# Both experts of a pair in one step of a causal attention stage, scored in turn from the two halves of the array

### What does this kernel compute?

```python
x = moe_ref(attention(q, k, v))            # two earlier stages, untouched here
B, S, D = 4, 576, 512; E, Hd = 4, 64       # S is four tiles of 128 rows and one of 64
for e in range(E):
    q, k, v = x @ wq[e], x @ wk[e], x @ wv[e]
    scores = (q @ k.T) / sqrt(Hd)
    scores = where(causal, -1e9, scores)   # row i sees keys 0 to i
    a = exp(scores - scores.max(-1)); a /= a.sum(-1) + 1e-9
    ye = a @ v @ wo[e]
    out += (gate weight of e, if e is in the token's top 2) * ye
```

### Which lines change?

Each step now takes query tile `i` of both experts of pair `n`. For the four full tiles the three score matmuls alternate between the experts, each from its own 64 rows of the array into its own bank. The last query tile of both experts (64 rows each) becomes one 128-row tile: the queries of the two experts are kept side by side in `qeh`, `qel`, zero in the other expert's partitions, so one full-height matmul gives both. The mask is added by fp32r matmuls in place of bf16 ones. `LAG` goes: a tile is transposed in its own step, after the projection chunks of that step. `scales`, `turn_scales` and the two `expert_values` of the last pair come together in step `i == 0` of the next. There are four rotating banks for projections and transposes in place of three.

```diff
-DENSE = (6, 7, 3)
-LAG = 3
+DENSE = (2, 3, 6, 7)
+TPP = 2 * (ST - 1) + 1
...
+    for n in range(NPAIR):
+        b, odd = divmod(n, 2)
+        q = [("proj_qk", n + 1, c) for c in range(4)] if n + 1 < NPAIR else []
+        fill = [[], [], [], [], []]
+        if odd:
+            if b:
+                o = [("proj_out", b - 1, s) for s in range(ST)]
+                fill[0], fill[1], fill[2] = o[0:1], o[1:3], o[3:5]
+            if n + 1 < NPAIR:
+                x = [("split_x", b + 1, k) for k in range(MT)]
+                fill[0], fill[1] = fill[0] + x[0:2], fill[1] + x[2:4]
+            fill[3], fill[4] = q[0:2], q[2:4]
+            if not b:
+                fill[2], fill[3], fill[4] = q[0:1], q[1:2], q[2:4]
+        else:
+            v = [("proj_v", b, s) for s in range(ST)]
+            fill[0], fill[1], fill[2] = q[0:1], v[0:2], v[2:4]
+            fill[3] = v[4:5] + q[1:2]
+            fill[4] = [("compare", b), ("choose", b), ("weigh", b)] + q[2:4]
+        for i in range(ST):
+            steps.append(("expert_scores", n, i))
+            steps += fill[i]
+            if i == 0 and n:
+                steps += [("scales", n - 1), ("turn_scales", n - 1), ("expert_values", n - 1, 0),
+                          ("expert_values", n - 1, 1), ("normalize", n - 1)]
+            steps.append(("turn_p", n, i))
...
+            def expert_scores(n, i):
+                q = n % 2
+                if i == 0:
+                    pe.wait_ge(*drained["proj_qk", n, 3])
+                for e in tiles(i):
+                    bank_free(("tile", tile_at(n, i, e)))
+                if i < ST - 1:
+                    qc, kc = slice(i * P, (i + 1) * P), slice(0, width(i))
+                    for x, y, first in ((qh, kh, True), (qh, kl, False), (ql, kh, False)):
+                        for e in range(2):
+                            half = slice(64 * e, 64 * e + HD)
+                            mm(psum[:, e, kc], x[half, q, qc], y[half, q, kc], first, False)
+                    for e in range(2):
+                        mm(psum[:, e, qc], identR[:, :], causalR[:, :], False, True).then_inc(es_done, 1)
+                else:
+                    qeh_, qel_ = (x[:, q, :, :].rearrange("p e q -> p (e q)") for x in (qeh, qel))
+                    for z in range(2):
+                        kc = slice(z * HALF, (z + 1) * HALF)
+                        three(psum[:, z, 0:HALF], qeh_, qel_, kh[:, q, kc], kl[:, q, kc], True, z == 0)
+                    mm(psum[:, 1, HALF - LAST:HALF], identR[:, :], causalE[:, :], False, True
+                       ).then_inc(es_done, 1)
+
+            def turn_p(n, i):
+                for e in tiles(i):
+                    u = tile_at(n, i, e)
+                    pe.wait_ge(*drained["tile", u])
+                    bank_free(("turned", u))
+                    tb = bank["turned", u]
+                    for k in range(i + 1):
+                        kw = rows(k)
+                        if k == ST - 1:
+                            o = psum[0:kw, DENSE[(DENSE.index(tb) + 1) % len(DENSE)], 0:P]
+                        else:
+                            o = psum[:, tb, k * P:(k + 1) * P]
+                        done = pe.transpose(o, p_e[:, u % 4, k * P:k * P + kw], ident[:, :])
+                    done.then_inc(et_done, 1)
```

More of the change, by code:

```diff
@@ L62, in score_banks, with tile_at, tiles @@
     return (O0, O1) if n == 1 else (0, 1)
-def expert_banks(i):
-    return {0: (2,), 1: (0,), 2: (1,), 3: (2,), 4: (0, 1)}[i]
+def tile_at(n, i, e):
+    return TPP * n + 2 * i + (e if i < ST - 1 else 0)
+def tiles(i):
+    return range(2) if i < ST - 1 else range(1)
 def mix_steps(b):
@@ L161, in experts_order @@
     steps = [("consts3",)] + [("proj_qk", 0, c) for c in range(4)]
[L162 to L198, removed]
@@ L199, in experts_order @@
+    n = NPAIR - 1
+    steps += [("scales", n), ("turn_scales", n), ("expert_values", n, 0), ("expert_values", n, 1),
+              ("normalize", n)]
     return steps + [("proj_out", B - 1, s) for s in range(ST)]
@@ L256, in bank_turns @@
         if kind == "expert_scores":
[L257 to L261, removed]
-            take(step, DENSE[dense])
-            dense = (dense + 1) % 3
+            _, n, i = step
+            if i == ST - 1:
+                take(("tile", tile_at(n, i, 0)), 0, 1)
+            else:
+                for e in range(2):
+                    take(("tile", tile_at(n, i, e)), e)
+        elif kind == "expert_values" and step[2] == 0:
+            take(("A", step[1]), PA)
+            take(("B", step[1]), PB)
+        elif kind in ("proj_qk", "proj_v", "proj_out"):
+            take(step, DENSE[dense])
+            dense = (dense + 1) % len(DENSE)
+        elif kind == "turn_p":
+            _, n, i = step
+            if i == ST - 1:
+                take(("turned", tile_at(n, i, 0)), DENSE[dense], DENSE[(dense + 1) % len(DENSE)])
+            else:
+                for e in range(2):
+                    take(("turned", tile_at(n, i, e)), DENSE[(dense + e) % len(DENSE)])
+            dense = (dense + 2) % len(DENSE)
         elif kind == "turn_scales":
@@ L293, in bass_attention_mixer_moe @@
         base = -(-nc.sbuf_base // 32) * 32
-        (ident, ident16, causal16, causal, U), at_w1 = place(
+        (ident, identR, causalR, causalE, causal, U), at_w1 = place(
             base,
-            ("ident", [P, P], F32), ("ident16", [P, P], BF16), ("causal16", [P, P], BF16),
-            ("causal", [P, P], F32), ("U", [P, B, MT, S], F32))
+            ("ident", [P, P], F32), ("identR", [P, P], F32R), ("causalR", [P, P], F32R),
+            ("causalE", [P, LAST], F32R), ("causal", [P, P], F32), ("U", [P, B, MT, S], F32))
         (wc1h, wc1l), at_free = place(
@@ L336, in bass_attention_mixer_moe @@
         assert end_w <= at_free
-        (qh, ql, kh, kl, vph, vpl, pTh, pTl), end3 = place(
+        (qh, ql, kh, kl, qeh, qel, vph, vpl, pTh, pTl), end3 = place(
             at_h,
@@ L340, in bass_attention_mixer_moe @@
             ("kh", [P, 2, S], F32R), ("kl", [P, 2, S], F32R),
+            ("qeh", [P, 2, 2, LAST], F32R), ("qel", [P, 2, 2, LAST], F32R),
             ("vph", [P, ST, NE, P], F32R), ("vpl", [P, ST, NE, P], F32R),
@@ L453, in qk_chunk, with q_parts, q_place, tile_raw @@
                 slice(z * HALF, (z + 1) * HALF)
[L455 to L459, removed]
+        def q_parts(c):
+            if c == 0:
+                return [(slice(0, HALF), slice(0, P), None)]
+            cut = HALF - LAST
+            return [(slice(0, cut), slice(0, P), None)] + [
+                (slice(cut, HALF), slice(64 * e, 64 * e + 64), e) for e in range(2)]
+        def q_place(whole, last, n, c, part):
+            cols, half, e = part
+            if e is None:
+                return whole[half, n % 2, c * HALF + cols.start:c * HALF + cols.stop]
+            return last[half, n % 2, e, :]
+        def tile_raw(n, i, e):
+            if i == ST - 1:
+                return psum[:, 0:2, 0:HALF]
+            return psum[:, e, 0:width(i)]
         def v_halves(x, n, s):
@@ L468, in v_raw, with turned @@
                 "p (a c d) -> p a c d", c=2, d=HD)
[L470 to L480, removed]
+        def turned(n, i, e, t):
+            tb = bank["turned", tile_at(n, i, e)]
+            if i < ST - 1:
+                return [(psum[:, tb, 0:(i + 1) * P].rearrange("p (k q) -> p k q", q=P),
+                         t[:, e, 0:(ST - 1) * S].rearrange("p (k q) -> p k q", q=S)[
+                             :, 0:i + 1, i * P:(i + 1) * P])]
+            tb2 = DENSE[(DENSE.index(tb) + 1) % len(DENSE)]
+            return [(psum[:, tb, :].rearrange("p (k e q) -> p e k q", e=2, q=LAST),
+                     t[:, :, 0:(ST - 1) * S].rearrange("p e (k q) -> p e k q", q=S)[
+                         :, :, :, i * P:S]),
+                    (psum[0:LAST, tb2, 0:P].rearrange("p (e q) -> p e q", e=2),
+                     t[0:LAST, :, (ST - 1) * S:PT_COLS])]
         def scale_rows(part):
@@ L773, in proj_v @@
                 done.then_inc(pv_done, 1)
[L775 to L779, removed]
-                    pe.wait_ge(*drained["proj_qk", n, 3])
[L781 to L805, removed]
+            def expert_scores(n, i):
+                q = n % 2
+                if i == 0:
+                    pe.wait_ge(*drained["proj_qk", n, 3])
+                for e in tiles(i):
+                    bank_free(("tile", tile_at(n, i, e)))
+                if i < ST - 1:
+                    qc, kc = slice(i * P, (i + 1) * P), slice(0, width(i))
+                    for x, y, first in ((qh, kh, True), (qh, kl, False), (ql, kh, False)):
+                        for e in range(2):
+                            half = slice(64 * e, 64 * e + HD)
+                            mm(psum[:, e, kc], x[half, q, qc], y[half, q, kc], first, False)
+                    for e in range(2):
+                        mm(psum[:, e, qc], identR[:, :], causalR[:, :], False, True).then_inc(es_done, 1)
```

(125 more changed lines are left out.)

### What did one profiled run look like?

How to read it: one execution, slowest core, us unless ns; L and a number is a source line. 1 busy time by engine, 2 the same in 40 slices (tenths; PEclk the granted TensorE clock), 3 DMA queues, 4 the chain that set the end, 5 groups by cost and what they waited for, 6 DMA issues and landing times.

```text
span 806.8 us, 17479 instructions
## 1 busy us (share of the span) xinstructions
PE 762.3 (94%) x7392; PEld 684.8 (85%) x7392; DVE 373.4 (46%) x866; ACT 271.7 (34%) x808; POOL 123.8 (15%) x140
## 2 busy tenths in 40 slices
PE   3798988979999999999999999999999999999997
PEld 2676867868999999999999999988788788788776
DVE  5787685864452312131213112625645645644542
ACT  1654453444340302020112111124444444444441
POOL 3553232320020000000000000450200300200000
PEclk9999987979999999999999999999799999999997
DMA  7664342420300000000000000300000100100011
GB/s 228 170 200 138 98 149 77 124 65 2 132 26 2 1 2 1 2 1 1 1 1 2 1 1 1 105 1 2 1 1 2 53 7 1 41 20 1 15 46 59
DMA packets 34924, 35.81 MB, mean 44 GB/s; under 512 B 2656, under 2 KB 24352, under 8 KB 34848
## 3 DMA queue, kind: packets, MB, share of 16 engines
q1 hardware_dynamic: 34848, 34.72, 14.2%
HBM read 29.99 MB, written 4.72 MB: 43 GB/s over the span
## 4 chain that ended last, share of the span: by engine, by line
PE 79%; DVE 9%; issue 3%; ACT 3%; POOL 2%; DMA 2%; SPq 1%; DVEq 0%; ACTq 0%; POOLq 0%
PE psum L595 71%; PE psum L800 3%; PE psum L673 2%; PE psum L688 1%; PE psum L637 1%; DVE s_loc L1103 1%; PE psum L832 1%; DVE wc2l L1068 1%; POOL wpl L1330 1%; PE psum L645 1%; DVE nmx L1266 1%; DVE m_loc L1101 1%; DVE s_loc L1096 1%; DMA wt1l_raw<-w_tok 1%; SPq L522 1%
## 5 line engine op out<-in xcount | busy, mean ns | idle before, releaser
L965 ACT ACTIVATE hh<-psum 128x288 fp32r<-128x288 f32 x96 | 39.5, 411 | 244.9 <-PE psum L595 244.9
L595 PE MATMUL psum<-hh,wc2h 128*128 128x288 f32 x384 | 114.0, 297 | 1.0 <-DVE wc2l L1068 1.0
L595 PE MATMUL psum<-uh,wc1h 128*128 128x288 f32 x384 | 113.5, 296 | 0.0
L595 PE MATMUL psum<-hl,wc2h 128*128 128x288 f32 x384 | 113.3, 295 | 0.0
L595 PE MATMUL psum<-uh,wc1l 128*128 128x288 f32 x384 | 113.1, 294 | 0.0
L595 PE MATMUL psum<-ul,wc1h 128*128 128x288 f32 x384 | 113.0, 294 | 0.0
L595 PE MATMUL psum<-hh,wc2l 128*128 128x288 f32 x384 | 112.9, 294 | 0.0
L1156 DVE SCALAR_TENSOR_TENSOR hl<-psum,hh 128x288 fp32r<-128x288 f32 x96 | 43.9, 457 | 109.2 <-ACT hh L965 109.2
L1011 ACT ACTIVATE p_e<-psum,nmx 128x128 f32<-128x128 f32 (+4 forms) x80 | 45.6, 570 | 92.0 <-DVE nmx L1266 92.0
L595 PEld LDWEIGHTS psum<-hh,wc2h 128*128 128x128 f32 x384 | 71.9, 187 | 1.9 <-issue 1.7
L595 PEld LDWEIGHTS psum<-hh,wc2l 128*128 128x128 f32 x384 | 72.3, 188 | 0.0
(11 more groups left out here) (158 smaller groups left out, 1734.2 us busy)
## 6 DMA issues: line engine op xcount, KB each, us to landing
v_win<-v SPq DMA_DIRECT2D x64, 80.0 KB
k_in<-kT SPq DMA_DIRECT2D x16, 291.0 KB, 4.2
q_in<-qT SPq DMA_DIRECT2D x16, 288.0 KB, 3.1
v_rows<-v SPq DMA_DIRECT2D x32, 144.0 KB
out<-outs SPq DMA_DIRECT2D x16, 256.0 KB, 2.0
wc1l_raw<-w_ch SPq DMA_DIRECT2D x12, 256.0 KB, 3.3
wc2l_raw<-w_ch SPq DMA_DIRECT2D x12, 256.0 KB, 4.9
wpl_raw<-w_proj SPq DMA_DIRECT2D x4, 386.0 KB, 4.6
```

The costliest lines, as they stand in the source:

```text
L595: return pe.matmul(o, lhsT, rhs, start=first, stop=last, skip_group_check=True)
L965: act.activation(hh[:, m, :], psum[:, bank["ch1", b, z, m], 0:HALF], ACT.Relu).then_inc(hh_done, 1)
```

### What were the times without the change?

| what | value |
| --- | --- |
| median of 3 runs | 805.13 us (804.0 to 808.89) |
| the profiled execution | 809.06 us, its span 806.8 us |
| TensorE matmul busy | 762.3 us, 94% of the span |
| TensorE weight load busy | 684.8 us, 85% |
| VectorE, ScalarE, GpSimd busy | 373.4, 271.7, 123.8 us (46%, 34%, 15%) |
| mean granted TensorE clock | 0.968 of full |
| share of TensorE in the chain that ended last | 79% |
| stretch of the experts | about 529 us to the end |

### What was predicted before the run?

The prediction took TensorE's matmul stream to bound the experts. It set 33 us added against 27 saved, +6 us, plus 7 us for the clock: 818 us, range 790 to 842, chance of slower by over 1% 0.59.

### Faster or slower?

The edit cost 2.2% of the run time.

The changed kernel takes 824.96 us (median of 4 runs, 819.41 to 826.0) against 804.57 us (4 runs, 803.8 to 808.89): ratio 1.0224, 95% interval 1.0185 to 1.0264. It is slower by 20.4 us. The spans of the two profiled executions, from which the fences come, differ by 17.0 us (823.8 and 806.8).

The account below looks back on a forecast made before the run.

Parts of the forecast that it names:

- The scores get cheaper through overlap: Experts' scores on TensorE: 4.2 us saved a pair with overlap, 2.8 without, times 8; 22 to 33 us, 27 in the sum.
- About 3 us idle in each of 7 pairs for the scales, 21 us: TensorE waits while VectorE finishes maxima, a chunk's low part and the scales: about 3 us in 7 pairs, 21 us added.
- 8 us where pairs 1 and 7 lack projection work: Steps with little or no projection work leave the chain maximum, exponential, transpose open: 8 us added.
- 4 us for the split copies and the later start: The split copies and the later start were claimed to add 4 us.
- 7 us for the clock: TensorE's clock after new stalls: if about half draw out 1.2 GHz, some 4.5 us each, 7 us or more added.
- The best case, 790 us: Halves overlap fully (33 us saved), stalls nearer 2 us, clock stays at 2.4 GHz: 790 us; no chance of its own given.

### Why was the prediction right, and where its terms were off?

The forecast was slower, 818 us within 790 to 842; measured were 824.96 us against 804.57. The main cause is the one it named: TensorE waits for the scales (`scw`) right where VectorE makes them, 26.5 us in place of 3.9, and idles into the lower clock. With the two blocks of value matmuls put ahead of the scales' transposes, and nothing else changed, the kernel took 785.71 us: 39.3 us less than the changed kernel (34.7 less in the experts' stretch of the profiled executions), and 2.5% faster than the kernel before (ratio 0.9753, 0.9681 to 0.9826). The work that the change saves was real; one wait, with the lower clock after it, turned it into a loss.

Point by point:

- *The scores get cheaper through overlap, and with the joined last tile, fewer transposes and fewer switches 27 us are saved (22 to 33).* The mechanism was right and the size too small. The six score matmuls of a fourth tile of both experts took 0.90 us, the three of one alone 0.89. With the masks the tile took 1.18 us where one had taken 0.93; a pair's scores fell by 3.1 us, 25 in all. The whole is best read where the waits are short and the clock alike: with the values moved ahead TensorE was busy for 233.7 us in the experts at a clock of 0.95, the kernel before for 268.2 us at 0.96. That is about 34 us, above the upper end of the term. With a full-height matmul between the two experts' scores, so that they never stand side by side, the kernel took 849.66 us, 24.7 more than the changed one. The prediction priced the overlap at 1.4 us a pair, 11 in all; the 24.7 also hold a lower clock (0.88 against 0.91) and a slower start of the next matmul behind an fp32r mask.
- *About 3 us idle in each of 7 pairs for the scales, 21 us.* Right: that wait grew from 3.9 to 26.5 us, 22.6 more, the last pair's included. It is not even, though: 2.2 to 2.4 us in pairs 2, 4, 6 and 7, and 4.5 to 4.8 us in pairs 1, 3 and 5. In pairs 1, 3 and 5 VectorE also casts the next batch's input, and GpSimd's subtractions meet the scales: a product of 0.82 us took 1.54. With the two casts moved behind the last pair's normalizing, the waits for the scales fell to 18.6 us and the time to 810.22 us. The Trainium skill, "SBUF — State Buffer", section "Who interferes with whom", has VectorE and GpSimd share a pair of ports by an exclusive lock, which the first to come holds for its whole instruction while the other stands still; the trace agrees, with 1.37 us, beside a GpSimd subtraction of about 1.4, for an operation that takes 0.16 us undisturbed.
- *8 us where pairs 1 and 7 lack projection work.* Roughly right: the waits for the exponentials are 6.9 us in all, about 5.1 of them in pairs 1 and 7; the rest are 0.89 us each in pairs 3 and 5.
- *4 us for the split copies and the later start.* Mis-sized. TensorE waits for the low part of a key chunk before the first scores of all eight pairs, 10.0 us against 1.1, because the last chunk now stands directly ahead of them in the list. The prediction did not name this wait. With the chunks a step earlier, on top of the values ahead of the scales' transposes, it fell from 10.3 to 2.8 us, but another wait for the scales took its place (791.45 us, against 785.71 with the values moved alone).
- *7 us for the clock.* Mis-sized, the largest error on the cost side, and already in the sum: half of seven stalls at 4.5 us each are about 16 us, not 7. With throwaway matmuls in the waits for the scales, which make no wait shorter, the clock of the stretch went from 0.91 to 0.97 and the time from 824.96 to 811.24 us: 13.7 us (11.4 in the experts' stretch) for these places alone. After a wait of 4.81 us TensorE worked a window of 4 us at 0.50, which is 1.2 GHz. The Trainium skill, "TensorE: Matmul & The Clock Gate", section "HAM oscillation — how this bites in real kernels", says that a long enough wait sends the array back to half its clock, so that the burst after it starts slow; the trace agrees for the waits of 4.5 to 4.8 us. The shorter ones went both ways: after 2.37 us in pair 2 the clock stayed at 1.00, after 2.36 and 2.37 us in pairs 4 and 6 it was 0.58 and 0.57.
- *The best case, 790 us.* Its own terms do not give it: 805 less 33 saved, with 14 us for seven stalls of 2 us and the 8 and 4 us kept, is 798. That the kernel with the values moved ahead took 785.71 us does not bear it out: there the stalls for the scales were not shorter but gone, all but the last (3.1 us), and about 34 us were saved.

As an estimate from these rows: 22.6 us for the scales, 8.9 for the key chunk, 6.9 for the exponentials and 15 for the clock (0.09 of 293.4 us against 0.04 of 277.9) are 53 us, less 34 saved gives 19. Measured are 15.5 us in the experts' stretch and 17.0 in the whole span of the two profiled executions, and 20.4 between the medians. The prediction's 40 less 27 gave 13. It came near the time because both of its sides were too small, and that is luck.

### What carries over to other kernels?

When work is joined into fewer, denser steps, the slack between a producer on one engine and its consumer on another goes too. List what each engine has between the two, and put an independent block there: here 5.4 us of value matmuls (at full clock) only had to change places with five small transposes. Price an idle of TensorE by the clock after it as well as by its length, and look at which engines' operations now meet. Before praising an order of issue, take the order away alone: here the kernel without turns took 823.29 us, no longer than the one with them.

### What did the runs show of the hardware that was not expected?

- Matmuls of the two halves of the array need not be issued in turn. With three matmuls of one expert ahead of three of the other, the fourth in the program started at 614.4 us with the first, ahead of the second at 614.7 us, and the kernel took 823.29 us, where the one that takes turns has 824.96. The six took 0.89 us, 0.90 in turn, where three of one expert alone took 0.89. A full-height matmul between them ended the overlap: 1.14 us for each expert with its mask, and 849.66 us for the kernel.
- Behind a 128-column mask matmul in bf16 the next full-height matmul started after 0.04 us, behind the same mask in fp32r after 0.16 us, and after 0.25 us where the next was one of 64 rows. The change had made the masks fp32r and so gave back a part of what it saved.
- Equal waits were not followed by the same clock: after 2.37 us it stayed at 1.00 once, after 2.36 and 2.37 us it was 0.58 and 0.57. The length of the wait alone did not tell what the clock would do.
